# Token halves in buffers of their own before a soft MoE layer, with maxima per batch, other slots for weights, 4 KB weight rows, and slices moved by another queue

### What is the reference?

```python
# soft layer (x: 2304 x 512)
logits = x @ phi                                  # 2304 x 32
d = np.exp(logits - logits.max(0)); d /= d.sum(0) + 1e-09
slot_input = (d.T @ x).reshape(8, 4, 512)
for e in range(8):
    h = np.maximum(slot_input[e] @ w1[e], 0.0)
    slot_out[e] = h @ w2[e]
c = np.exp(logits - logits.max(1)); c /= c.sum(1) + 1e-09
x = c @ slot_out                                  # then the dense layer
# dense layer
P = np.exp(x @ w_gate - (x @ w_gate).max())       # then 8 rounds of even rows and columns
for e in range(8):
    out += P[:, e:e+1] * (np.maximum(x @ w1[e], 0.0) @ w2[e])
```

### What was edited?

The transposes take the first two tiles of each batch first; xT becomes two tensors, of the first 256 tokens of each batch and of the other 320, with logits for one after the other, and the slots under the first are released after the first half. The exponentials for the weighted sum are taken with the maximum of each batch, straight from PSUM, and scaled to the common maximum afterwards. Three tensors (hs1, hT0, hT1) swap places with three new slots, which are released when the weighted sum is done. The second matrices are laid out on the host so that a chunk has 4 KB in a row for each partition, not two times 2 KB. ScalarE, not SyncE, issues the moves of the dense layer's slices to `a_all`. The gate's maximum and rounds begin one step later, and most fillers in the second matrix go.

```diff
-SINK_AT = 3
+SINK_AT = 4
...
+HALF = [2 * P, S - 2 * P]
+XT_ORDER = [BT * b + j for b in range(B) for j in range(2)] + [BT * b + j for b in range(B) for j in range(2, BT)] + list(range(BT * B, NT))
+SWAPPED = 3
...
+    if NSLOT <= n < NSLOT + SWAPPED:
+        return n, 1
...
-    xT = at("xT", [P, KT, N], XT0)
+    xT = [at("xT0", [P, KT, B, HALF[0]], XT0), at("xT1", [P, KT, B, HALF[1]], XT0 + KT * B * HALF[0] * 4)]
...
     wslot = [at(f"wslot{i}", [P, F], SL0 + SLOT * i if i < BASE_SLOTS else XT0 + SLOT * (i - BASE_SLOTS) if i < BELOW
-                else SL0 - SLOT if i == BELOW else C3 - N * 4 - 2 * D * 4)
-             for i in range(NSLOT)]
+                else SL0 - SLOT if i == BELOW else C3 - N * 4 - 2 * D * 4 if i < NSLOT else X0 + P * 4 + D * 4 + F * 4 + SLOT * (i - NSLOT))
+             for i in range(NSLOT + SWAPPED)]
+    hs1, hT0, hT1 = [at(name, shape, SL0 + SLOT * SLOT_ORDER[i])
+                     for i, (name, shape) in enumerate((("hs1", [P, F]), ("hT0", [P, FT, P]), ("hT1", [P, FT, P])))]
...
-    (spart, sinT, hs0, hs1, hT0, hT1, so0, so1, cT4, csp, aq), R2 = run(X0, [
-        ("spart", [P, D], FP32), ("sinT", [P, KT, NS], FP32), ("hs0", [P, F], FP32), ("hs1", [P, F], FP32),
-        ("hT0", [P, FT, P], FP32), ("hT1", [P, FT, P], FP32), ("so0", [P, D], FP32), ("so1", [P, D], FP32),
+    (spart, sinT, hs0, _), R2 = run(X0, [
+        ("spart", [P, D], FP32), ("sinT", [P, KT, NS], FP32), ("hs0", [P, F], FP32), ("hs1_was", [P, SWAPPED * F], FP32)])
+    (so0, so1, cT4, csp, aq), R2 = run(R2, [
+        ("so0", [P, D], FP32), ("so1", [P, D], FP32),
         ("cT4", [P, 5, P], FP32), ("csp", [P, NT, 4, NS], FP32), ("aq", [P, F // 4], FP32)])
...
-    w2_c = moe_w2.rearrange("e (c i p) d -> e c p i d", p=P, i=2)
     w1b_c = moe2_w1.rearrange("e (kt p) f -> e kt p f", p=P)
-    w2c_c = moe2_w2.rearrange("e (c i p) d -> e c p i d", p=P, i=2)
-    w2b_c = moe2_w2.rearrange("e (c p) d -> e c p d", p=P)
...
-            if n >= NSLOT:
+            if s >= NSLOT:
+                eng.wait_ge(spart_ready, 1)
+            elif n >= NSLOT:
 
                 eng.wait_ge(chunk_used, SLOT_ORDER.index(s) + 1)
...
             elif n < 2 * CHUNKS:
-                eng.dma_start(wslot[s][:, :].rearrange("p (i d) -> p i d", i=2), w2_c[4 * hf + g, r]).then_inc(slot_loaded[s], 16)
+                eng.dma_start(wslot[s][:, :], moe_w2[4 * hf + g, r]).then_inc(slot_loaded[s], 16)
...
                 if n == BASE_SLOTS + 2:
+                    sp.wait_ge(lgp_ready, 1)
+                elif n == BASE_SLOTS + 2 + KT * B * HALF[0] * 4 // SLOT:
                     sp.wait_ge(lgp_ready, 2)
...
-                sp.dma_start(w2first[:, 2 * i:2 * i + 2, :], w2c_c[0, i]).then_inc(w2first_loaded[i], 16)
+                sp.dma_start(w2first[:, 2 * i:2 * i + 2, :].rearrange("p i d -> p (i d)"), moe2_w2[0, i]).then_inc(w2first_loaded[i], 16)
...
-                    sp.dma_start(w2raw[:, w % 2, :], w2b_c[e, w]).then_inc(w2_loaded[w % 2], 16)
+                    sp.dma_start(w2raw[:, w % 2, :], moe2_w2[e, w // 2][:, D * (w % 2):D * (w % 2) + D]).then_inc(w2_loaded[w % 2], 16)
...
-                if p >= 2:
-
-                    done = LATE_PASSES[1 if p == 2 else 3][1]
-                    sp.wait_ge(a_hi, 6 if p == 2 else 8)
-                    sp.wait_ge(a_lo, 6 if p == 2 else 8)
-                    for g, e in enumerate(done):
-                        move_a(sp, g, e)
...
+            act.wait_ge(cmax_found, 1)
+            A(ex_l[:, :HALF[0]], ps[4][:, :HALF[0]], ACT.Exp, bias=sm[:, 1:2], accum_out=sm[:, 2:3]).then_inc(d_exp, 1)
+            A(ex_l[:, HALF[0]:S], ps[5][:, :HALF[1]], ACT.Exp, bias=sm[:, 1:2], accum_out=sm[:, 3:4])
+            A(ex_l[:, S:S + LEFT], ps[5][:, HALF[1] - LEFT:HALF[1]], ACT.Exp, bias=sm[:, 1:2]).then_inc(d_exp, 1)
+
+            A(lg[:, :HALF[0]], ps[4][:, :HALF[0]], ACT.Copy)
+            A(lg[:, HALF[0]:S], ps[5][:, :HALF[1]], ACT.Copy)
+            A(lg[:, S:S + LEFT], ps[5][:, HALF[1] - LEFT:HALF[1]], ACT.Copy).then_inc(lg_act, 1)
+
+            act.wait_ge(cmax_spread, 1)
             act.wait_ge(cmax_stored, 1)
-            A(ex_l[:, :], lg[:, :S], ACT.Exp, bias=sm[:, 1:2], accum_out=sm[:, 2:3]).then_inc(d_exp, 1)
-
+            A(sm[:, 24:25], ps[1][:, 0:1], ACT.Exp, bias=sm[:, 0:1]).then_inc(group_scaled, 1)
...
+            A(spart[:, :], ps[2][:, :], ACT.Copy, scale=sm[:, 27:28]).then_inc(spart_stored, 1)
...
+                            if p % 2 == 1:
+                                act.wait_ge(a_lo, 5 + p)
+                                for g, done in enumerate(LATE_PASSES[p][1]):
+                                    move_a(act, g, done)
...
+            V.reduce_max(sm[:, 25:26], ps[4][:, :HALF[0]], AX.X)
+            dve.wait_ge(lgp_ready, 2)
+            link(V.reduce_max(sm[:, 26:27], ps[5][:, :HALF[1]], AX.X))
+            V.tensor_scalar(sm[:, 1:2], sm[:, 25:26], sm[:, 26:27], -1.0, ALU.max, ALU.mult).then_inc(cmax_found, 1)
+            V.tensor_tensor(sm[:, 0:1], sm[:, 25:26], sm[:, 26:27], ALU.max).then_inc(cmax_stored, 1)
...
+            dve.wait_ge(dtok_ready, 1)
+            full_tiles(d_tok, ps[6]).then_inc(d_stored, 1)
...
+            left_tiles(d_tok, ps[7]).then_inc(d_stored, 1)
+            dve.wait_ge(d_exp, 2)
+            dve.wait_ge(group_scaled, 1)
+            V.scalar_tensor_tensor(out=sm[:, 28:29], in0=sm[:, 2:3], scalar=sm[:, 3:4], in1=sm[:, 24:25], op0=ALU.add, op1=ALU.mult).then_inc(group_summed, 1)
+            dve.wait_ge(dsum_ready, 1)
+            link(V.tensor_scalar(sm[:, 29:30], ps[1][:, 8:9], 1e-9, None, ALU.add))
+            link(V.reciprocal(sm[:, 29:30], sm[:, 29:30]))
+            V.tensor_tensor(sm[:, 27:28], sm[:, 29:30], sm[:, 24:25], ALU.mult).then_inc(dsum_inverted, 1)
...
-                            gate_maximum(step)
+                            gate_maximum(step - 1)
...
+            for n, T in enumerate(XT_ORDER):
+                if T // BT == B - 1:
+                    pe.wait_ge(divided, NI * (U - 1) + T % BT + 1)
+                elif T == NT - 1:
                     pe.wait_ge(divided, NI * U)
...
-            half = S // 2
             for nh in range(2):
-
-                tiles = BT * (B - 1) + 3 if nh == 0 else NT
-                pe.wait_ge(xt_act, (tiles + 1) // 2)
+                tiles = 2 * B if nh == 0 else NT
+                pe.wait_ge(xt_act, tiles // 2)
                 pe.wait_ge(xt_dve, tiles // 2)
                 for kt in range(KT):
                     for g in range(B):
-                        col = S * g + half * nh
-                        ins = M(ps[4 + nh][NS * g:NS * g + NS, :half], phi_sb[:, kt, :], xT[:, kt, col:col + half], start=(kt == 0), stop=(kt == KT - 1))
+                        ins = M(ps[4 + nh][NS * g:NS * g + NS, :HALF[nh]], phi_sb[:, kt, :], xT[nh][:, kt, g, :], start=(kt == 0), stop=(kt == KT - 1))
                 ins.then_inc(lgp_ready, 1)
-            pe.wait_ge(lg_dve, 1)
+            keep_warm(8, ps[3])
...
+            by_token(ex_l).then_inc(dtok_ready, 1)
+            pe.wait_ge(cmax_stored, 1)
+            TR(ps[0][0:1, 0:P], sm[:, 0:1], ident[:, :]).then_inc(cmax_row, 1)
+            keep_warm(6, ps[3])
+            pe.wait_ge(d_stored, 1)
+            for j in range(BT):
+                if j == 1:
+                    pe.wait_ge(cmax_negated, 1)
+                    M(ps[1][:, 0:1], rowt[0:1, :], one1[:, :], start=True, stop=True).then_inc(cmax_spread, 1)
+                if j == 3:
+                    pe.wait_ge(group_summed, 1)
+                    M(ps[1][:, 8:9], gsel[:, :], sm[:, 28:29], start=True, stop=True).then_inc(dsum_ready, 1)
+                for g in range(B):
+                    M(ps[2][NS * g:NS * g + NS, :], d_tok[:, BT * g + j, :], x_sb[:, BT * g + j, :], start=(j == 0), stop=False)
+            pe.wait_ge(d_stored, 2)
+            for g in range(B):
+                rows, T = slice(LEFT * (g % 2), LEFT * (g % 2) + LEFT), BT * B + g // 2
+                ins = M(ps[2][NS * g:NS * g + NS, :], d_tok[rows, T, :], x_sb[rows, T, :], start=False, stop=True)
+            ins.then_inc(spart_ready, 1)
             pe.wait_ge(lg_act, 1)
-            for j in range(BT + 1):
-                ins = TR(ps[6 + j // 4][:, P * (j % 4):P * (j % 4) + P], lg[:, P * j:P * j + P], ident[:, :])
-            ins.then_inc(ltok_ready, 1)
-            keep_warm(3, ps[3])
-            pe.wait_ge(cmax_found, 1)
-            TR(ps[4][0:1, 0:P], sm[:, 0:1], ident[:, :]).then_inc(cmax_row, 1)
-            keep_warm(4, ps[3])
-            pe.wait_ge(cmax_all, 1)
-            M(ps[5][:, NS:2 * NS], ones[0:1, :], sm[0:1, 48:48 + NS], start=True, stop=True).then_inc(cmax_spread, 1)
-            pe.wait_ge(cmax_negated, 1)
-            M(ps[5][:, 0:1], rowt[0:1, :], one1[:, :], start=True, stop=True).then_inc(cmax_spread, 1)
-            keep_warm(12, ps[3])
-
-            pe.wait_ge(d_exp, 1)
-            for T in range(NT):
-                g = T % 4
-                if T == 8:
-
```

(117 more changed lines are left out.)

### Where does the old version spend its time?

How to read it: one execution, slowest core, us unless ns; L and a number is a source line. 1 busy time by engine, 2 the same in 40 slices (tenths; PEclk the granted TensorE clock), 3 DMA queues, 4 the chain that set the end, 5 groups by cost and what they waited for, 6 DMA issues and landing times.

```text
span 1101.0 us, 19053 instructions
## 1 busy us (share of the span) xinstructions
PE 1086.3 (99%) x7865; PEld 889.1 (81%) x7865; DVE 481.5 (44%) x939; ACT 312.0 (28%) x669; POOL 8.4 (1%) x20
## 2 busy tenths in 40 slices
PE   8999999899999999999999999999999999999998
PEld 8999964577688888888888888888888888888886
DVE  6898852235553433334334333442343324433332
ACT  5566531222122333223212222222132212222210
POOL 1000000000000000000000000000000000000000
PEclk9999999999999999999999999999999999999999
DMA  7676349948531010011001100110011001000111
GB/s 258 225 267 228 112 159 359 384 165 249 158 96 39 20 49 10 1 29 39 11 1 29 49 1 3 34 43 1 1 39 39 1 1 40 18 1 32 45 48 48
DMA packets 39957, 91.65 MB, mean 83 GB/s; under 512 B 5184, under 2 KB 5440, under 8 KB 39872
## 3 DMA queue, kind: packets, MB, share of 16 engines
q1 hardware_dynamic: 39872, 90.42, 24.7%
HBM read 82.02 MB, written 4.72 MB: 79 GB/s over the span
## 4 chain that ended last, share of the span: by engine, by line
PE 96%; DMA 2%; ACT 1%; DVE 1%; issue 0%; SPq 0%; POOL 0%; POOLq 0%; ACTq 0%
PE ps L1111 24%; PE ps L1110 24%; PE ps L1109 24%; PE pj L1091 6%; PE pj L795 4%; PE ps L826 4%; PE ps L857 3%; PE ps L972 1%; PE ps L1044 1%; DMA wslot<-in_moe_w_dram 1%; PE ps L810 1%; PE ps L1004 1%; PE pj L910 1%; DMA w1late<-in_moe_w_dram 1%; PE pj L780 1%; PE ps L780 1%
## 5 line engine op out<-in xcount | busy, mean ns | idle before, releaser
L1111 PE MATMUL ps<-w2hl,hsp 128*128 128x512 f32 x1152 | 452.1, 392 | 0.0
L1110 PE MATMUL ps<-w2hl,hsp 128*128 128x512 f32 x1152 | 450.6, 391 | 0.0
L1109 PE MATMUL ps<-w2hl,hsp 128*128 128x512 f32 x1152 | 449.2, 390 | 0.1
L715 DVE SCALAR_TENSOR_TENSOR hsp<-pj,hsp 128x384 fp32r<-128x384 f32 x382 | 191.0, 552 | 523.1 <-ACT hsp L465 523.1
L465 ACT ACTIVATE hsp<-pj 128x384 fp32r<-128x384 f32 x382 | 162.3, 492 | 650.5 <-PE pj L1091 650.5
L1111 PEld LDWEIGHTS ps<-w2hl,hsp 128*128 128x128 f32 x1152 | 216.2, 188 | 45.9
L1109 PEld LDWEIGHTS ps<-w2hl,hsp 128*128 128x128 f32 x1152 | 216.4, 188 | 43.6 <-issue 1.3
L1110 PEld LDWEIGHTS ps<-w2hl,hsp 128*128 128x128 f32 x1152 | 216.2, 188 | 42.0
L723 DVE SCALAR_TENSOR_TENSOR acc<-ps,p_cur,acc 128x512 f32<-128x512 f32 x126 | 93.6, 743 | 12.8 <-PE ps L1111 12.8
L1091 PE MATMUL pj<-ct,a_cur 128*128 128x384 f32 x288 | 68.2, 338 | 0.0
L1091 PEld LDWEIGHTS pj<-ct,a_cur 128*128 128x128 f32 x288 | 53.2, 187 | 9.4
(11 more groups left out here) (153 smaller groups left out, 512.0 us busy)
## 6 DMA issues: line engine op xcount, KB each, us to landing
wslot<-in_moe_w_dram SPq DMA_DIRECT2D x68, 512.0 KB, 7.0
w1late<-in_moe_w_dram SPq DMA_DIRECT2D x56, 256.0 KB, 5.4
w2raw<-in_moe_w_dram SPq DMA_DIRECT2D x56, 256.0 KB, 2.6
vb<-in_v_dram SPq DMA_DIRECT2D x8, 650.0 KB, 4.0
qT<-in_q_dram SPq DMA_DIRECT2D x8, 576.0 KB, 3.8
out_dram<-acc SPq DMA_DIRECT2D x16, 256.0 KB, 2.0
kT<-in_k_dram SPq DMA_DIRECT2D x7, 576.0 KB, 6.1
a_all<-ast SPq DMA_DIRECT2D x28, 128.0 KB, 2.3
```

Source lines behind the costliest of these rows:

```text
L715: V.scalar_tensor_tensor(out=hsp[par][:, 1, ft, :], in0=hidden_bank(n, ft)[:, :CH], scalar=0.0, in1=hsp[par][:, 0, ft, :].bitcast(FP32), o ...
L1109: M(ps[4 + tt][:, :], hi, w[:, 0, ft, :], start=(ft == 0), stop=False)
L1110: M(ps[4 + tt][:, :], hi, w[:, 1, ft, :], start=False, stop=False)
L1111: ins = M(ps[4 + tt][:, :], lo, w[:, 0, ft, :], start=False, stop=(ft == FT - 1))
```

### How long did it take before?

| | |
|---|---|
| median of 3 runs | 1102.98 us (1102.78 to 1103.21) |
| the profiled execution | 1102.92 us, span in the trace 1101.0 us |
| PE busy | 1086.3 us (99%) |
| PEld (weight loads) | 889.1 us (81%) |
| DVE busy | 481.5 us (44%) |
| ACT busy | 312.0 us (28%) |
| granted TensorE clock | 1.000 over the span |
| moved by DMA | 91.65 MB, 83 GB/s over the span |
| chain that ended last | PE 96%, DMA 2%, ACT 1%, DVE 1% |

### What happened to the run time?

Change in run time: +0.86%.

The kernel became slower: 1112.48 us (median of 4 runs, 1110.39 to 1114.70) against 1103.03 us before, a ratio of 1.0086 (95% interval 1.0066 to 1.0106). Forecast was 1095.9 us.

The account below looks back on a forecast made before the run. Where the change acts, weight transfers, not TensorE, were taken to bind. Stream 6.3 us (2.2 + 2.1 + 2), the ended 0.53 us wait and 0.3 us from the gate gave 7.1 us: 1095.9 us, 8 in 10 between 1093.5 and 1098.9.

Parts of the forecast that it names:

- an earlier, unbroken and faster stream: Weight chunks of 512 KB: 2.2 us from slots freed earlier, 2.1 us from swapped slots, 2 us from 4 KB rows; 6.3 us.
- SyncE's issue behind the logits: Stream break from 149 to 155 us: four slots come free after the first half of the logits, about 2.2 us earlier.
- The break at 169 us: From 168 to 172 us the stream ran at 187 GB/s for want of used slots; three swapped slots save 2.1 us.
- rows of 4 KB: Second-matrix loads: 409 GB/s against 385 for 2 KB rows; over 32 chunks, some 43 us of transfers, 2 us saved.
- the shorter routing chain: No common maximum before the exponentials: saves TensorE about 2 us, which it needs to keep ahead of the weight stream.
- the fillers which go are only room: Fillers (transposes of the identity) in the first layer's second matrix: removing them was given no cost.
- the wait of 0.53 us for a late weight: Opening of the second layer: moves on ScalarE's queue free SyncE's, so this wait ends.
- The gate's later start: Opening of the second layer: starting the gate later gives some 0.3 us.
- ScalarE idles most of that stage, so I expect nearly none of it: Opening of the second layer: of the 14.9 us that ScalarE might be held by issuing, nearly none was expected to count.
- the hold: Strongest opposing case: 28 moves hold ScalarE 14.9 us, priced from sixteen SyncE issues in 8.50 us; if all reaches TensorE, 1110.8 us.
- nothing changes after 320 us: Rest of the kernel after 320 us: no gain or loss forecast.

### Why was the prediction wrong?

The main cause: ScalarE issues 28 DMAs in two blocks, and is held for 10.89 and 8.35 us in which it computes nothing; what waits behind it reached TensorE as two waits of 6.02 and 5.71 us, with a stretch at half clock behind each. With this one part put back on SyncE, the kernel took 1096.54 us in place of 1112.48 us; with this one part put into the kernel before, that took 1117.25 us against 1102.17 us.

- That transfers and not TensorE bind the weights of the soft layer, and that an earlier, unbroken and faster stream saves 6.3 us: right in the mechanism, and in size where the clock held. SyncE's issue behind the logits came 2.15 us earlier once the 1.0 us by which this execution ran late are taken off (154.50 against 155.65 us). The break at 169 us went from 187 to 359 GB/s, and rows of 4 KB moved 409 GB/s against 385. From the first transposed x tile to the product of the dense layer's first weights, the kernel before took 68.82 us. Two profiles in which the clock stayed full there (more fillers; ScalarE issuing 8 moves of each block) show 62.88 and 62.62 us, so 5.9 and 6.2 us saved; the profile after and that with the moves put back, whose clock fell there, show 64.30 and 65.36 us, so 4.5 and 3.5 us. With the moves put back the kernel gained 5.6 us on its runs of before, against 7.1 us predicted for the whole.
- That the shorter routing chain saves TensorE about 2 us: from the first transposed x tile to the first product of the soft layer's weights it is 23.42 us in place of 24.49, so 1.07 us.
- That the fillers which go are only room: partly wrong, and small. In the profile after, TensorE waits 2.17 us for the last weights and then runs at a clock of 0.57 from 204 to 208 us, so that the group takes 2.46 us and not 1.92. A run with more fillers, the moves put back, kept the full clock there, but its time was the same (1096.80 against 1096.54 us).
- That moving the slices from another queue ends the wait of 0.53 us for a late weight: right, and with SyncE moving them again the wait was 1.54 us. What it saves is at most a tenth of what it cost. The gate's later start, put at 0.3 us, may have given 0.2: with the moves put back the stretch from 207.39 to 327.88 us took 0.8 us longer than the same steps before (211.47 to 331.15 us), with a wait for late weights that was 1.0 us longer. No run isolates it.
- "ScalarE idles most of that stage, so I expect nearly none of it": this is the step that failed. The prediction had named the hold, a price of 14.9 us for it, and the time that would follow if all of it reached TensorE, 1110.8 us, and then put the term at nearly nothing because ScalarE idles on average. What counts is not how much ScalarE idles in the stage but how long the next thing behind the issues may wait. The kernel before shows it:

```profile
269.69 10.13 SPq L260 DMA_DIRECT2D a_all<-ast  x16
...
273.13 1.25 ACT L465 ACTIVATE hsp<-pj 128x384 fp32r<-128x384 f32 x3 [6.63 <-PE pj L1091]
...
277.02 0.43 DVE L678 TENSOR_REDUCE sm<-p_tok 128x8 f32<-128x144 f32 x1
...
278.75 0.28 PE L1127 MATMUL pj<-sm,ones 128*128 128x8 f32 x2
```

The hidden tiles came to ScalarE 3.4 us after the moves began (273.13 against 269.69 us), and from there VectorE's low halves and gate sums took 4.3 us; TensorE asked for the sums 1.3 us after they were there (278.75 against 277.45 us). So a hold of 3.4 + 1.3 = 4.7 us was free, and all beyond it reaches TensorE: 10.89 - 4.7 = 6.2 us, measured 6.02 us. In the second block less was free: 8.35 - 5.71 = 2.6 us with 12 issues, and 5.79 - 3.14 = 2.65 us in the run in which ScalarE issued 8. No late weights stand before the hidden tiles there, so TensorE begins them 0.8 us after the issues begin (307.92 against 307.12 us) and not 3.0 us (268.75 against 265.73 us). The kernel before gives nearly the same for this block: ScalarE took the tiles 1.2 us after the moves began (304.37 against 303.14 us), and TensorE asked 1.3 us after the sums were there (309.99 against 308.69 us), so 2.5 us were free. What was free in both blocks stood in the trace of before when the prediction was made.
- The price of the hold was also too low, 14.9 us against 10.89 + 8.35 = 19.2 us measured: it was taken from 16 loads of weights (8.50 us), while the 16 moves themselves took SyncE 10.13 us in the same trace. That 1110.8 us came near the measured 1112.48 us is chance: of 19.2 us of hold 11.7 us became waits, and most of the rest of the loss is TensorE at half its clock.
- That a wait costs only its own length was taken for granted too. The two waits add up to 11.7 us; against the kernel before, the loss from 267 to 343 us is 15.8 us. Behind each wait TensorE ran at half its clock: at 0.50 until about 286 us behind the first, and at 0.50 from 318 to 322 us behind the second. Half of these stretches (281.0 to 286 us, 319.9 to about 323.6 us) is 2.5 + 1.8 = 4.3 us, an estimate from the windows; it is near the 4.1 us that are left over, but no run separates the clock from the waits.
- That nothing changes after 320 us: right but for the end of the second hold; from 343 us on the spans are 11.8 to 11.9 us apart.

With only 8 issues by ScalarE in each block, and SyncE issuing the others, the waits were 0.78 and 3.14 us and the kernel took 1101.77 us: the loss follows the length of the block, beyond what is free, and is not a fixed price of each move.

The Trainium skill, page "DMA: Bandwidth & Descriptors", section "Issuing engines are not separate DMA queues", says that DMAs of all engines run on the same 16 DMA engines, and that issuing from several saves only the sequencer's time to issue, "usually small relative to the DMA itself". No run here tests the sharing. That the time to issue is saved agrees: 16 moves were issued in 6.0 us by two queues side by side, in 11.00 us by SyncE alone. That this time is small is not enough here: one issue takes 0.68 us and the move lands 2.9 us after it, but 16 in a row fill 10.89 us of ScalarE's program. The Trainium skill, page "TensorE: Matmul & The Clock Gate", Part 1, says that a gate sets the clock by how busy TensorE has been; the 0.50 behind the waits of 6.02 and 5.71 us agrees.

### What carries over to other kernels?

DMAs issued from a computing engine are instructions in its program: price a block by the issue time that the trace already shows for the same shape (here 0.63 us on SyncE in the kernel before, 0.68 us on ScalarE after), and set it against the slack of the first result behind it, followed through every engine that takes its results in order, not against the engine's mean idle time. Keep such blocks on a queue whose engine computes nothing, or split them so that each part fits the slack. Where a wait of several microseconds reaches TensorE, add the stretch at half clock behind it.

### What did the runs show that was not expected?

- The hold reached TensorE by a way that has nothing to do with the data moved: ScalarE's hidden tiles, then VectorE's low halves, then the gate's column sums, which the gate needs for each step. From the end of each hold to TensorE's start it was 4.4 us (276.67 to 281.03 and 315.51 to 319.86 us).
- The half clock does not follow from the length of a wait alone: from 204 to 208 us, behind a wait of 2.2 us before the last weights, it was at 0.57 and 0.64 in two profiles and at 1.00 in a third. The waits before that one differ too (0.84, 1.89 and 0.52 us), and why the third kept its clock stays open.
- Rows of 4 KB moved 409 GB/s, and rows of 2 KB 385 GB/s, with the 16 DMA engines full in both.
